# Expert inputs turned piece by piece, weights held back, and ranking rounds respaced in a fused attention and mixture-of-experts kernel

**Trace summary.** The page is one execution under the profiler, slowest core; times in us unless marked ns, Lnnn a source line. Parts: engine busy times, 40 slices in busy tenths (PEclk is TensorE's granted clock), DMA queues, the critical chain, the costliest instruction groups (busy, mean ns, idle before and its releaser), DMA issues.

```text
span 895.0 us, 17483 instructions
## 1 busy us (share of the span) xinstructions
PE 846.1 (95%) x6605; PEld 790.2 (88%) x6605; DVE 503.9 (56%) x1618; ACT 344.8 (39%) x814; POOL 290.1 (32%) x306
## 2 busy tenths in 40 slices
PE   6999999962999999999999999999999999999998
PEld 6999999951998998899899889998998899899996
DVE  6667676757667386466628462666376466632111
ACT  4666666621333432433333233333332433433222
POOL 1333233413124422622432244225322522532223
PEclk9999999965899999999999999999999999999999
DMA  6666666414203121230412040403121240312000
GB/s 154 168 153 158 152 154 156 112 28 121 83 13 121 44 76 37 86 107 13 122 44 76 1 121 1 123 9 122 54 65 55 68 114 5 121 60 61 1 1 35
DMA packets 117252, 71.42 MB, mean 80 GB/s; under 512 B 61616, under 2 KB 103600, under 8 KB 117168
## 3 DMA queue, kind: packets, MB, share of 16 engines
q1 hardware_dynamic: 114192, 60.85, 25.2%
q0 software_dynamic: 2976, 9.44, 3.4%
HBM read 60.83 MB, written 9.44 MB: 79 GB/s over the span
## 4 chain that ended last, share of the span: by engine, by line
PE 65%; DVE 10%; DMA 2%; issue 1%; ACT 1%; POOL 1%; SPq 0%; POOLq 0%; DVEq 0%
PE hp L1148 11%; PE hp L1150 10%; PE hp L1149 10%; PE acc L1218 7%; PE acc L1220 7%; PE acc L1219 7%; PE acc L1148 4%; PE acc L1150 3%; PE acc L1149 3%; PE rt L1102 2%; DVE test L1360 2%; DVE h_raw L1561 1%; DMA rows<-x_rows,tokens 1%; DVE wa_l L1498 1%; DMA wa_raw<-in_moe_w_dram 1%
## 5 line engine op out<-in xcount | busy, mean ns | idle before, releaser
L1078 POOL TENSOR_TENSOR h_l<-h_raw,h_h 128x256 fp32r<-128x256 f32 (+1 forms) x128 | 103.6, 809 | 268.2 <-ACT h_h L1315 268.0
L1148 PE MATMUL hp<-xy_h,res_h 128*128 128x256 f32 (+1 forms) x512 | 154.6, 302 | 2.3 <-DVE h_raw L1561 2.3
L1561 DVE TENSOR_TENSOR h_raw<-hp,gate 128x256 f32<-128x256 f32 (+1 forms) x128 | 58.3, 456 | 171.1 <-ACT gate L1307 170.1
L1149 PE MATMUL hp<-xy_l,res_h 128*128 128x256 f32 (+1 forms) x512 | 151.4, 296 | 0.0
L1150 PE MATMUL hp<-xy_h,res_l 128*128 128x256 f32 (+1 forms) x512 | 151.3, 295 | 0.0
L1064 POOL TENSOR_TENSOR wb_l<-wb_raw,wb_h 128x512 fp32r<-128x512 f32 x64 | 86.5, 1353 | 139.6 <-ACT wb_h L1261 139.4
L1307 ACT ACTIVATE gate<-hp 128x256 f32<-128x256 f32 (+1 forms) x128 | 52.4, 409 | 171.0 <-PE hp L1150 170.0
L1218 PE MATMUL acc<-res_h,h_h 128*128 128x512 f32 x288 | 116.7, 405 | 0.0
L1220 PE MATMUL acc<-res_h,h_l 128*128 128x512 f32 x288 | 113.6, 395 | 0.0
L1219 PE MATMUL acc<-res_l,h_h 128*128 128x512 f32 x288 | 113.5, 394 | 0.0
L1148 PEld LDWEIGHTS hp<-xy_h,res_h 128*128 128x128 f32 x512 | 96.6, 189 | 8.5 <-DVE h_raw L1561 4.9
(11 more groups left out here) (214 smaller groups left out, 1754.3 us busy)
## 6 DMA issues: line engine op xcount, KB each, us to landing
wa_raw<-in_moe_w_dram SPq DMA_DIRECT2D x64, 256.0 KB, 2.9
wb_raw<-in_moe_w_dram SPq DMA_DIRECT2D x64, 256.0 KB, 3.1
q_rows<-in_q_dram SPq DMA_DIRECT2D x32, 128.0 KB, 3.8
k_rows<-in_k_dram SPq DMA_DIRECT2D x32, 128.0 KB, 3.0
v_rows<-in_v_dram SPq DMA_DIRECT2D x32, 128.0 KB, 2.4
stage<-in_moe_w_in_dram SPq DMA_DIRECT2D x8, 512.0 KB, 4.5
x_rows<-x_rows_sb SPq DMA_DIRECT2D x16, 256.0 KB, 4.2
stage<-in_moe_w_out_dram SPq DMA_DIRECT2D x8, 512.0 KB, 4.6
```

The costliest lines, as they stand in the source:

```text
L1078: pool.tensor_tensor(h_l[:, cols], h_raw[:, cols], h_h[:, cols].bitcast(FP32), ALU.subtract).then_inc(g_low, 1)
L1148: nc.tensor.matmul(out_, weights_h, cols_h, start=start, stop=False)
L1149: nc.tensor.matmul(out_, weights_h, cols_l, start=False, stop=False)
L1561: nc.vector.tensor_tensor(h_raw[:, h_cols(s, f)], hp[(A_NO[s, f] - 1) % 2][:, 0:width], gate[:, 0:width], ALU.mult).then_inc(g_done, 1)
```

**Starting point.**

| what | value |
|---|---|
| time, median of 3 | 894.79 us (894.15 to 895.1) |
| profiled execution, its own time | 896.79 us |
| its span in the trace | 895.0 us |
| TensorE busy | 846.1 us (95%) |
| VectorE, ScalarE, GpSimd busy | 503.9, 344.8, 290.1 us |
| mean granted clock | 0.975 of full |

**Task.**

```python
# attention: B, H, S, D = 4, 8, 576, 64; causal window 128, bias by head
scores = scale * np.matmul(q, k.transpose(0, 1, 3, 2))
scores = np.where(mask, scores + bias[None], -1000000000.0)
attn = softmax(scores)                      # written out in the source
x = (attn @ v) as rows of 512               # 2304 tokens x 512

# experts: E = 8, 288 tokens each (cap), hidden 1024
logits = x @ w_gate
order = np.argsort(-logits.flatten())       # greedy: best pair first,
for idx in order:                           # until a token or expert is taken
    tok, e = (int(idx) // E, int(idx) % E)
    if assigned[tok] >= 0 or counts[e] >= cap:
        continue
    assigned[tok] = e
    counts[e] += 1
out[mask] = np.maximum(x[mask] @ w1[e], 0.0) @ w2[e]      # for each expert

# dense part for all tokens, hidden 2048
h = x @ w_in
return (h * (1.0 / (1.0 + np.exp(-h)))) @ w_out
```

**Change tried.** The last pair's x is turned in two parts, three tiles before the last weighted values and two behind, with ScalarE doing both copies. In the first expert's ranking VectorE's two pieces are 14 and 6 tiles of the 20, where they were 10 and 10. Of the first expert's eight first weight tiles only two are loaded ahead; the third and all behind it wait until GpSimd has sent the gathers, and the splits of five of the eight tiles move into the slots. The three gathered pieces are each turned into a bank of their own, and copied and split as they land (the last one in two halves, over two banks). The hooks of later experts get other slots, the first one's set-up too, and the splits of an expert's first four tiles go three slots further behind hook 9.

```diff
-LG = P
+def main_tiles(g):
+    return TB - 1 if g + 1 < NG else TB - 2
+def logits_at(g):
+    return P * (TB - main_tiles(g))
...
-            def turn_x(g):
+            def turn_x_main(g):
                 c = slice(P * (g % PAIRS), P * (g % PAIRS + 1))
                 to = bank("x", g)
-                pe.wait_ge(norm_done, tiles_of_pair(g))
-                for t in range(TB - 1):
+                pe.wait_ge(norm_done, tiles_of_pair(g) if g + 1 < NG else TILES_TO[NS - 2])
+                for t in range(main_tiles(g)):
                     last = nc.tensor.transpose(to[:, P * t:P * (t + 1)], x_rows[:, t, c], ident[:])
                 last.then_inc(turned, 1)
+            def turn_x_end(g):
+                c = slice(P * (g % PAIRS), P * (g % PAIRS + 1))
                 to = bank("e", g)
-                nc.tensor.transpose(to[:, 0:P], x_rows[:, TB - 1, c], ident[:]).then_inc(turned, 1)
-
-            def gate_logits(g):
-
-                to = m_ps[TURN_NO["e", g] % 2]
+                pe.wait_ge(norm_done, tiles_of_pair(g))
+                for n, t in enumerate(range(main_tiles(g), TB)):
+                    last = nc.tensor.transpose(to[:, P * n:P * (n + 1)], x_rows[:, t, c], ident[:])
+                last.then_inc(turned, 1)
+            def gate_logits(g, tiles):
+                to, o = m_ps[TURN_NO["e", g] % 2], logits_at(g)
                 pe.wait_ge(wg_loaded, 16)
-                pe.wait_ge(x_taken, g + 1)
-                pe.wait_ge(e_taken, g + 1)
-                for t in range(TB):
-                    last = nc.tensor.matmul(to[:, LG + E * t:LG + E * (t + 1)], xT[:, P * t:P * (t + 1)],
+                if tiles.start == 0:
+                    pe.wait_ge(x_taken, g + 1)
+                if tiles.stop == TB:
+                    pe.wait_ge(e_taken, g + 1)
+                for t in range(tiles.start, tiles.stop):
+                    last = nc.tensor.matmul(to[:, o + E * t:o + E * (t + 1)], xT[:, P * t:P * (t + 1)],
                                             wg[:, g % PAIRS, :], start=True, stop=True)
-                last.then_inc(lg_done, 1)
+                if tiles.stop == TB:
+                    last.then_inc(lg_done, 1)
             def scores(s):
...
-                    turn_x(g - 1)
+                    turn_x_main(g - 1)
+                    turn_x_end(g - 1)
                 if kind == 3 and g >= 1:
-                    gate_logits(g - 1)
+                    gate_logits(g - 1, slice(0, TB))
+            turn_x_main(NG - 1)
             weighted_values(NS - 1)
-            turn_x(NG - 1)
-            gate_logits(NG - 1)
+            bank("e", NG - 1)
+            gate_logits(NG - 1, slice(0, main_tiles(NG - 1)))
+            turn_x_end(NG - 1)
+            gate_logits(NG - 1, slice(main_tiles(NG - 1), TB))
         @block.scalar
...
                     act.wait_ge(lg_done, g)
-                nc.scalar.activation(xT[:, full:TB * P], m_ps[n % 2][:, 0:P], ACT.Copy).then_inc(e_taken, 1)
+                w = P * main_tiles(g)
+                nc.scalar.activation(xT[:, w:TB * P], m_ps[n % 2][:, 0:TB * P - w], ACT.Copy).then_inc(e_taken, 1)
+            def copy_x_last(g):
+                n = TURN_NO["x", g]
+                w = P * main_tiles(g)
+                act.wait_ge(turned, n + 1)
+                act.wait_ge(lg_done, g)
+                nc.scalar.activation(xT[:, 0:w], m_ps[n % 2][:, 0:w], ACT.Copy).then_inc(x_taken, 1)
             def exponentials(s):
...
+            copy_x_last(NG - 1)
             copy_x_end(NG - 1)
         @block.vector
...
-            copy_x(NG - 1)
             add_logits(NG - 1)
             for part in range(3):
...
-SETUP_AT = {FIRST[2 * _j - 2] + 3: _j for _j in range(1, E)}
-HOOK_LIST = {_j: [FIRST[2 * _j - 2] + _n for _n in (8, 9, 12, 13, 16, 17, 21, 22, 24, 25, 28, 31, 33)]
-             for _j in range(1, E)}
+SETUP_AT = {FIRST[2 * _j - 2] + (5 if _j == 1 else 3): _j for _j in range(1, E)}
+HOOK_LIST = {_j: [FIRST[2 * _j - 2] + _n for _n in ((9, 10, 12, 13) if _j == 1 else (8, 9, 12, 13))
+                  + (16, 20, 24, 25, 28, 29, 32, 35, 39)] for _j in range(1, E)}
...
 BLOCK = 32
 BLOCKS = CAP // BLOCK
-SECOND = 512
+AHEAD = 14
+SECOND = 672
...
-LOADS = sorted([(kind, w) for w in range(E * FT1) for kind in "ab"], key=lambda load: load_key(*load))
-SPLIT_A, SPLIT_B = {}, {}
+LOADS = sorted([(kind, w) for w in range(RING, E * FT1) for kind in "ab"], key=lambda load: load_key(*load))
+LOADS = [("a", 0), ("a", 1), ("b", 0), ("a", 2), ("b", 1), ("a", 3), ("b", 2), ("b", 3)] + LOADS
+SPLIT_A, SPLIT_B = {0: [3]}, {0: [0], 1: [1], AT[0, "b", 0]: [2], AT[0, "b", 1]: [3]}
 for _w in range(RING, E * FT1):
     _s, _f = tile_stage(_w)
     if _f < RING:
-        _n = max(FIRST[_s - 1] + 13, HOOK_LIST[_w // FT1][CLOSE[_w // FT1] - 1] + 6) + 2 * _f
+        _n = max(FIRST[_s - 1] + 13, HOOK_LIST[_w // FT1][CLOSE[_w // FT1] - 1] + 9) + 2 * _f
         SPLIT_A.setdefault(_n, []).append(_w)
         SPLIT_B.setdefault(_n, []).append(_w)
...
-        halves = [test[:, o:o + KW[0] * NT // 2].rearrange("p (t k) -> p t k", k=KW[0]) for o in (0, SECOND)]
+        pieces = [test[:, o:o + KW[0] * n].rearrange("p (t k) -> p t k", k=KW[0])
+                  for o, n in ((0, AHEAD), (SECOND, NT - AHEAD))]
         onehot = test[:, 0:NT * BLOCK].rearrange("p (t k) -> p t k", k=BLOCK)
         token_parts = early[:, 0:2 * NT * BLOCKS].rearrange("p (t g) -> p t g", t=NT)
...
+                if (kind, w) == LOADS[2]:
+                    sp.wait_ge(fetch_sent, 1)
                 if kind == "a":
                     if w >= RING:
...
-            for w in range(RING):
-                low_b(w)
             for n, (s, kind, f) in enumerate(SLOTS):
                 if n in STORE_AT:
...
-                    for t in range(NT // 2):
+                    for t in range(AHEAD):
                         nc.tensor.matmul(rt[:, 0:E], test[:, KW[0] * t:KW[0] * t + P], choice[:, t, :],
                                          start=(t == 0), stop=False)
                 if (j, h) > (0, 0):
                     pe.wait_ge(dve_part, HOOKS_TO[j] + h)
                 if h < CLOSE[j] and h % 2 == 0:
-                    for t in range(NT // 2 if j == 0 and h > 0 else 0, NT):
-                        o = KW[j] * t if j > 0 or h == 0 else SECOND + KW[0] * (t - NT // 2)
+                    for t in range(AHEAD if j == 0 and h > 0 else 0, NT):
+                        o = KW[j] * t if j > 0 or h == 0 else SECOND + KW[0] * (t - AHEAD)
                         last = nc.tensor.matmul(rt[:, 0:E], thresholds[:, o:o + P], choice[:, t, :],
                                                 start=(t == 0), stop=(t == NT - 1))
...
-                    last = nc.tensor.transpose(acc[c][:, GT * a:GT * (a + 1)], rows[:, a, P * c:P * (c + 1)],
+                    last = nc.tensor.transpose(acc[a + (a == GR - 1 and c >= 2)][:, GT * c:GT * (c + 1)], rows[:, a, P * c:P * (c + 1)],
                                                ident[0:GT, 0:GT])
-                    if a == GR - 1:
-                        last.then_inc(xt_done, 1)
+                if a < GR - 1:
+                    last.then_inc(piece_turned, 1)
+                else:
+                    last.then_inc(xt_done, DC)
             part(0, HOOKS[0] - 1)
             for n, (s, kind, f) in enumerate(SLOTS):
...
+        def first_cols(a):
+            return slice(X_COL[0] + GT * a, X_COL[0] + GT * (a + 1))
+        def first_bank(a, c, n):
+            return acc[a + (a == GR - 1 and c >= 2)][:, GT * c:GT * (c + n)].rearrange("p (c m) -> p c m", m=GT)
         @block.scalar
...
-            for w in range(RING):
-                high_a(w)
-                high_b(w)
-            for c in range(DC):
-                high_x(0, c, acc[c])
+            high_a(0)
+            high_a(1)
+            for a in range(GR - 1):
+                act.wait_ge(piece_turned, a + 1)
+                nc.scalar.activation(xy_h[:, :, first_cols(a)], first_bank(a, 0, DC), ACT.Copy).then_inc(piece_high, 1)
+            act.wait_ge(xt_done, DC)
+            for c in range(0, DC, 2):
+                nc.scalar.activation(xy_h[:, c:c + 2, first_cols(GR - 1)], first_bank(GR - 1, c, 2), ACT.Copy
+                                     ).then_inc(x_high, 2)
+            high_a(2)
             for n, (s, kind, f) in enumerate(SLOTS):
                 stage, i = STAGES[s]
...
                 if j == 0:
-                    t = NT // 2
-                    nc.vector.scalar_tensor_tensor(halves[0], rung[:, None, :].to_broadcast([P, t, k]),
-                                                   base[:, 0:1], keys[:, 0:t, None].to_broadcast([P, t, k]),
-                                                   ALU.add, ALU.is_le).then_inc(half_part, 1)
-                    nc.vector.scalar_tensor_tensor(halves[1], rung[:, None, :].to_broadcast([P, t, k]),
-                                                   base[:, 0:1], keys[:, t:NT, None].to_broadcast([P, t, k]),
```

(26 more changed lines are left out.)

**Predicted.** TensorE, busy 95% of the span, was taken to bound the kernel outside the stretch at 184 to 232 us. The terms 7.6 + 1.1 + 0.5 + 2.8 = 12.0 us gave 882.8 us, between 879.5 and 887.5.

**After the run.** The edit saved 1.6% of the run time.

| | us |
|---|---|
| before, median | 894.68 |
| changed, median | 881.2 |
| ratio, 95% interval | 0.9841 [0.9816, 0.9866] |
| spans of the two traces | 895.0 and 878.4 |

The changed kernel ran in 878.89, 880.12 and 882.28 us; its median of 881.2 also counts a disturbed execution of 1049.64 us, which the ratio leaves out (0.9841 of 894.68 is 880.4). The two traces differ by 16.6 us, the times by 13.5 to 14.6: the profiled execution of before (896.79 us) was itself some 2 us above its timed runs.

The account below looks back on a forecast made before the run.

Parts of the forecast that it names:

- the rounds: Ranking rounds of later experts, moved to other slots: 8.1 us of waits gone less about 0.5 us, -7.6 us.
- The handover: Stretch at 184 to 232 us where TensorE stands and is at half clock: three terms of 1.1, 0.5 and 2.8 us.
- The wait for out_tokens goes, 8.1 us: Last ranking round of each later expert: four slots behind its feeder instead of two, all 8.1 us of waiting goes.
- The other rounds may give back 0.5 us: Later experts' ranking: rounds other than the last may lose about 0.5 us of the gain.
- the term "7.6": Later experts' ranking: 8.1 us of waits for out_tokens, less about 0.5 us given back by other rounds, -7.6 us.
- The gate product of the last pair, 1.1 us: Before the first ranking: three of five x tiles turned and multiplied earlier, so about 1.1 of 2.27 us of logits goes.
- The ranking, 0.5 us: First expert's ranking: the 14 and 6 split leaves six matmuls, not ten, behind the second piece; 0.1 us per five rounds.
- The gather and the turning piece by piece, 2.8 us: Before the first expert product: fewer loads beside the gather and work by pieces bring it near 223.5, not 226.33 us.
- The held splits bring no new wait: First expert: six held weight loads and their splits are needed 6 us or more after its first product begins; no wait.
- The clock rises as long after the first product as now: TensorE's clock behind the first expert product: same delay to its rise as in the kernel before, no gain counted.
- The rival with a slower end: Held weights and moved splits starve TensorE by 2 us in each of eight stages, near 899 us; given little, slower 0.03.

Follow-up runs that it names:

- the handover alone: The changed kernel with the later experts' rounds, first set-up and splits back at their old slots, against the kernel before: 894.78 us, ratio 0.9999 [0.9989, 1.0009].

**Why the prediction was right, and which of its steps were not.**

The time was forecast at 882.8 us, between 879.5 and 887.5, and measured at 881.2 (ratio 0.9841 [0.9816, 0.9866]). The main cause of the gain is the respaced rounds: in the kernel before with only the new slots of the rounds, the time was 883.85 us against 894.65, 10.8 us less, and TensorE's stretch from the first dense product to the last shrank from 634.1 to 620.6 us, as it did with the whole change. The handover was worth nothing by itself (894.78 us against 894.65) and some 3 us on top of the new slots (883.85 to 880.4 or 881.2), where 4.4 us were forecast; the rounds were forecast at 7.6 us. So the nearness of the sum is in part luck: two steps missed in opposite directions.

- **The wait for out_tokens goes, 8.1 us.** Right. Before, the last round of each expert stood two slots behind the one that feeds it, and TensorE waited there 7 times for VectorE. With that round alone moved four slots later, the kernel took 886.27 us, 8.4 us less.
- **The other rounds may give back 0.5 us.** Wrong in sign. They brought another 2.4 us (886.27 to 883.85): TensorE's stretch from the first dense product to the last became 4.2 us shorter, and the first expert's stage 1.2 us longer. The prediction read one wait and passed over the six waits of 0.4 us for h_raw on the same list. They came from thresholds that VectorE made (2.11 us) one slot into a dense stage. Each listed pause also costs about 0.15 us more than the list says, for the tail of the product in front of it counts as busy: with the last round alone moved, 8.2 us of idle time went and the stretch became 9.3 us shorter. So the term "7.6" was 10.8 us in time.
- **The gate product of the last pair, 1.1 us.** Too small: the logits were complete 2.3 us earlier, for the products now run before TensorE's clock falls (1.38 us for all at a granted clock of 1.00, instead of 2.27 at 0.50). In the profiled run 1.7 us of it reached the next part, for the wait in between took 3.5 us; it took 2.8 in the kernel before and in four other kernels with this handover.
- **The ranking, 0.5 us.** Right: from its first product to the first gather 21.0 us instead of 21.5 (192.53 to 213.54, before 194.21 to 215.75).
- **The gather and the turning piece by piece, 2.8 us.** Right: from the first gather's issue to the first product 7.8 us instead of 10.6. The gathers landed in 3.2 us instead of 6.0. With the weight loads not held they took 6.1 us, and the first product came 10.5 us behind the first gather again, pieces or not. So the held loads carry this term; turning piece by piece gains nothing without them, and what it adds beside them no run shows.
- **The held splits bring no new wait.** This step failed. The first product came 5.0 us earlier, but with the handover alone the kernel took 894.78 us against 894.65: nothing. Low parts of w2 that GpSimd makes now run beside VectorE's set-up of the second expert. Operations of 0.32, 0.17 and 0.18 us took 1.46, 1.26 and 1.22 us there, and TensorE stood for 2.2 us. The first of the three met a low part that the change had held back. The other two met low parts that had their slots before; the change moved the set-up two slots later, towards them, and with the new slots alone one such operation took 1.26 us and TensorE stood for 1.2 us. With all low parts of the first expert left out but for 16 of 512 columns, the handover alone took 890.67 us and the changed kernel 877.38 us (ratio 0.9806 against 0.9841). How much is due to the held-back ones alone no run shows. I had looked only at when the weights are needed and at mean busy shares ("half busy"), not at which engines would run side by side. The trace of before had the sign: VectorE's thresholds of 128x1820 elements took 2.11 us in some places and 3.04 in others, as where they began 0.2 us behind such a low part (245.17 against 244.97 us). The Trainium skill says, in "GPSIMD Engine Reference", section "Key points", that GpSimd shares its SBUF interfaces with VectorE and contends with VectorE instructions of two SBUF inputs or in a two-port mode. The trace agrees for the comparison of 128x160 elements, which has two such inputs and went from 0.32 to 1.46 us; in which mode the other two operations ran, no row shows.
- **The clock rises as long after the first product as now.** Wrong: 3.0 us behind it instead of 5.6, worth about 1.3 us (half of the difference, as the clock is half). The four other kernels with the changed handover show 3.7 to 4.9 us, the two others with the old one 5.2 and 5.6. But a pause of 1.7 to 2.2 us in the first expert's stage was followed by a second stretch of about 3.4 us at 1.2 GHz in two of three profiled kernels that had one (the handover alone, and the change without the held loads), and not in the profiled run of the change itself. Whether this is what spreads the changed kernel's own times over 3.4 us is open; only one of its executions has a trace. The Trainium skill, in "TensorE: Matmul & The Clock Gate", section "What's actually happening", says that the number of products at the low clock varies from run to run of one kernel. The traces agree as far as they go: kernels with the same work for TensorE up to there show 3.0, 3.7, 4.2 and 4.9 us.

The rival with a slower end had the splits starve TensorE in each of eight stages. Splits did hold TensorE up, by way of VectorE, but in the first stage alone; from the first dense product on it was idle for 0.3 us in 620.6.

**What to carry to other kernels.**

On a list of an engine's waits, the short regular ones count too: those of 0.4 us and less, with their hidden tails, belong to what gave 2.4 us beside the 8.4 of the long ones. A consumer placed too few slots behind its producer is cured by moving it alone. And where work is moved on one engine, or a chain on another moved towards it, look at what will run side by side: low parts on GpSimd beside VectorE's set-up made TensorE stand for 1.7 to 2.2 us and, where the clock then fell, cost some 1.5 us more.

**What the runs showed of the hardware.**

- VectorE operations on 128x20 elements, 0.17 us by themselves, took 1.1 to 1.3 us beside a GpSimd 128x512 subtraction (1.3 us by itself) and ended within 0.1 us of its end; with GpSimd's cut to 16 columns they took 0.17 to 0.19 us. It works the other way too: where VectorE's thresholds of 128x1820 elements (2.12 us) had begun first, two such GpSimd subtractions took 4.18 us instead of 2.6; where GpSimd had begun first, the thresholds took 3.04 us.
- TensorE's granted clock fell from full to half when work had begun again: about 1 us behind the end of a pause of 1.7 us (the handover alone), and about 0.1 us behind one of 2.2 us (the loads not held). It stayed there for some 3.4 us. Behind the same pause of 2.2 us it stayed at full in the profiled run of the changed kernel.
- Indirect gathers of 96 rows of 2 KB took 3.1 to 3.2 us to land with few other transfers beside them, and 6.0 to 6.9 us among eight or nine weight loads of 256 KB.
